# Attention and two-layer MLP on one core: a new setup stage with six kv buffers, and the folded weight product moved from the setup into tile 0

## What was changed

- The ring of kv buffers grows from four to six. `down_full` moves into its last third, so GpSimd begins to scale weights only after all chunks are pooled. The queries of tile 1 are loaded after the last kv chunk, and `w_in1T` after `w_in1`; of the second layer, `w_in2` now comes ahead of `w_out2`.
- Tile 1's scores of key groups 0 to 4 move from between the keys to behind the spread of tile 0's maximum, and between tile 0's attention products; ScalarE copies them out between tile 0's exponentials.
- The 16 `mix` matmuls move from the setup into tile 0, steps 3 to 9 of its first layer.
- Eight subtractions of 128x512 for the low parts of the down weights move from VectorE to GpSimd, and both first casts of queries from VectorE to ScalarE. ScalarE casts the first layer's down weights ahead of `attended_hi(0)`, and two or three pieces of its up weights around `max_to_sbuf`.
- From tile 0's second layer on, nothing is changed.

```diff
 KV_KEYS = 64
-KV_RING = 4
+KV_RING = 6
 DMA = 16
...
     FIRST_SUMS_AT = 4
-
-    W2_HI_AT = {0: 4, 1: 5, 2: 6, 3: 7, 4: 0, 5: 1, 6: 2, 7: 3}
-    W2_LO_AT = {3: 0, 4: 1, 5: 2, 6: 3}
+    MIX_AT = {3: (0, 1, 2), 4: (3, 4, 5), 5: (6, 7), 6: (8, 9), 7: (10, 11), 8: (12, 13), 9: (14, 15)}
+    MIX_SPLIT_AT = 12
+
+    W2_HI_AT = {0: 0, 1: 1, 2: 2, 3: 3, 4: 4, 5: 5, 6: 6, 7: 7}
     WARM_UP = 18
...
         w_raw = [sb(f"w_raw{i}", [P, FF]) for i in range(2)]
-        down_full = sb("down_full", [P, FF])
         kv_full = sb("kv_full", [P, 4, P])
...
-        w_raw2 = kv_raw[:].rearrange("p r k w -> p (r k w)")
+        kv_flat = kv_raw[:].rearrange("p r k w -> p (r k w)")
+        w_raw2, down_full = kv_flat[:, 0:2 * FF], kv_flat[:, 2 * FF:3 * FF]
         w_in1T_sb = g_full[:].rearrange("p r n -> p (r n)")
...
                     sp.dma_start(q0_raw[:], qT[:, 0:TOK]).then_inc(q0_in, DMA)
-                if c == 4:
-                    sp.dma_start(q_raw[:], qT[:, TOK:2 * TOK]).then_inc(q_in, DMA)
+            sp.dma_start(q_raw[:], qT[:, TOK:2 * TOK]).then_inc(q_in, DMA)
             sp.dma_start(w_raw[1][:], w_out1).then_inc(w_in[1], DMA)
+            sp.dma_start(w_raw[0][:], w_in1).then_inc(w_in[0], DMA)
             sp.dma_start(w_in1T_sb, w_in1T).then_inc(w_in[2], DMA)
-            sp.dma_start(w_raw[0][:], w_in1).then_inc(w_in[0], DMA)
             sp.wait_ge(pooled_made, KV_CHUNKS)
+            sp.dma_start(w_raw2[:, 0:FF], w_in2).then_inc(w_in[3], DMA)
             sp.dma_start(w_raw2[:, FF:2 * FF], w_out2).then_inc(w_in[4], DMA)
-            sp.dma_start(w_raw2[:, 0:FF], w_in2).then_inc(w_in[3], DMA)
             load_queries(2)
...
+            def first_down_lo(i):
+                pool.wait_ge(down0_hi_made, i + 1)
+                nc.gpsimd.tensor_tensor(down_lo[0][:, piece(i)], w_raw[1][:, piece(i)], f32(down_hi[0][:, piece(i)]),
+                                        ALU.subtract).then_inc(down0_lo_made, 1)
+
             def queries_lo(u):
...
                                         ALU.subtract).then_inc(up1_lo_made, 1)
+
+            def second_down_lo(i):
+                pool.wait_ge(down1_hi_made, i + 1)
+                nc.gpsimd.tensor_tensor(down_lo[1][:, piece(i)], w_raw2[:, FF + i * PIECE:FF + (i + 1) * PIECE],
+                                        f32(down_hi[1][:, piece(i)]), ALU.subtract).then_inc(down1_lo_made, 1)
...
             nc.gpsimd.tensor_tensor(q0_lo[:], q0_raw[:], f32(q0_hi[:]), ALU.subtract).then_inc(q_split, 1)
-            keys_values_lo(1)
+            for c in range(1, KC):
+                keys_values_lo(c)
             queries_lo(1)
-            for c in range(2, KC):
-                keys_values_lo(c)
+            pool.wait_ge(pooled_made, KV_CHUNKS)
             pool.wait_ge(w_in[1], DMA)
...
                 first_up_lo(i)
-
+            for i in range(PIECES):
+                first_down_lo(i)
             for i in range(PIECES):
                 second_up_lo(i)
+            for i in range(PIECES):
+                second_down_lo(i)
             subtract_max(0)
...
+            def first_queries_hi(u):
+
+                act.wait_ge((q0_in, q_in)[u], DMA)
+                nc.scalar.copy((q0_hi, q_hi)[u][:], (q0_raw, q_raw)[u][:]).then_inc(q_hi_made, 1)
+
             def max_to_sbuf():
...
                         second_hi(W2_HI_AT[f])
+                    if first(t) and f == MIX_SPLIT_AT:
+                        act.wait_ge(mix_mul, 1)
+                        nc.scalar.copy(mix_hi[:], mix_ps).then_inc(mix_hi_made, 1)
                 nc.scalar.activation(warm_out[:], warm[:], ACT.Gelu_apprx_sigmoid)
...
             for c in range(KC):
+                if c == 0:
+                    first_queries_hi(0)
                 keys_values_hi(c)
-                if c == 0:
+                if c == 1:
                     begin_max()
-                else:
-                    scores_to_sbuf(0, c - 1)
+            first_queries_hi(1)
+            first_up_hi(0)
+            first_up_hi(1)
             max_to_sbuf()
+            first_up_hi(2)
             for c in range(KC + 1):
...
                     first_exponentials_hi(c - 1)
+                if c < KC - 1:
+                    scores_to_sbuf(0, c)
                 if c == KC - 2:
-                    first_up_hi(0)
-            for i in range(1, PIECES):
-                first_up_hi(i)
-            first_down_hi(0)
+                    first_up_hi(3)
+            for i in range(PIECES):
+                first_down_hi(i)
             attended_hi(0)
-            first_down_hi(1)
             scores_to_sbuf(0, KC - 1)
-            act.wait_ge(mix_mul, 1)
-            nc.scalar.copy(mix_hi[:], mix_ps).then_inc(mix_hi_made, 1)
             for f in range(LAG):
                 relu_hi(0, f)
-                if f < 2:
-                    first_down_hi(2 + f)
                 second_hi(W2_HI_AT[f])
...
                 dve.wait_ge(q_in, b * DMA + DMA)
-                if not first(b):
-                    dve.wait_ge(scores_done, b * KC)
+                dve.wait_ge(scores_done, b * KC)
                 nc.vector.tensor_copy(q_hi[:], q_raw[:]).then_inc(q_hi_made, 1)
...
-            def first_down_lo(i):
-                dve.wait_ge(down0_hi_made, i + 1)
-                nc.vector.tensor_tensor(down_lo[0][:, piece(i)], w_raw[1][:, piece(i)], f32(down_hi[0][:, piece(i)]),
-                                        ALU.subtract).then_inc(down0_lo_made, 1)
-
-            def second_down_lo(i):
-                dve.wait_ge(down1_hi_made, i + 1)
-                nc.vector.tensor_tensor(down_lo[1][:, piece(i)], w_raw2[:, FF + i * PIECE:FF + (i + 1) * PIECE],
-                                        f32(down_hi[1][:, piece(i)]), ALU.subtract).then_inc(down1_lo_made, 1)
-
             def relu_lo(t, f):
...
                     relu_lo(t, f)
-                    if first(t) and f in W2_LO_AT:
-                        second_down_lo(W2_LO_AT[f])
                     if first(t) and f == FIRST_SUMS_AT:
-                        first_down_lo(PIECES - 1)
                         first_inverse()
+                    if first(t) and f == MIX_SPLIT_AT:
+                        dve.wait_ge(mix_hi_made, 1)
+                        nc.vector.tensor_tensor(mix_lo[:], mix_ps, f32(mix_hi[:]), ALU.subtract).then_inc(mix_split, 1)
                     if score and f == QUERIES_AT:
...
-            first_max_at = {7: 1, 9: 2, 11: 3}
+            first_max_at = {7: 1, 9: 2}
             for c in range(KV_CHUNKS):
...
                 if c == 2:
-                    dve.wait_ge(q0_in, DMA)
-                    nc.vector.tensor_copy(q0_hi[:], q0_raw[:]).then_inc(q_hi_made, 1)
                     dve.wait_ge(alpha_in, DMA)
                     nc.vector.tensor_scalar(one_less[:], alpha_sb[:], -1.0, 1.0, ALU.mult, ALU.add).then_inc(alpha_made, 1)
-                if c == 5:
-                    queries_hi(0)
-                if c == 8:
-                    chunk_max(0, 1)
-                if c == 10:
-                    chunk_max(0, 2)
+            first_chunk_max(KC - 3)
             last_keys_lo()
...
             dve.wait_ge(lines_cleared, 2)
+            chunk_max(0, 1)
+            chunk_max(0, 2)
+            attended_lo(0)
             chunk_max(0, 3)
             chunk_max(0, 4)
-            attended_lo(0)
...
             first_sums_turned()
-            first_down_lo(0)
             relu_lo(0, 0)
             chunk_max(0, 5)
-            dve.wait_ge(mix_hi_made, 1)
-            nc.vector.tensor_tensor(mix_lo[:], mix_ps, f32(mix_hi[:]), ALU.subtract).then_inc(mix_split, 1)
             token_max(0, 0)
             relu_lo(0, 1)
-            first_down_lo(1)
             token_max(0, 1)
...
             token_max(0, 2)
-            first_down_lo(2)
             tile(0, True, True)
...
                     pe.wait_ge(scores_out, b * KC + c)
+                else:
+                    pe.wait_ge(max_row0_made, 1)
                 if first(b) and c == KC - 1:
...
                 if j == 0:
-                    pe.wait_ge(max_row0_made, 1)
                     pe.wait_ge(w_in[2], DMA)
...
                     up(t, 0, f)
+                    for j in MIX_AT.get(f, ()) if first(t) else ():
+                        step = mix(j)
+                        if j == CH - 1:
+                            step.then_inc(mix_mul, 1)
                     down(t, 0, f - LAG)
...
                     first_scores(c - 1)
-                if 1 <= c < KC - 1:
-                    scores(0, c - 1)
             first_scores(KC - 1)
-            scores(0, KC - 2)
...
             pe.wait_ge(col_max_done, 1)
-            pe.wait_ge(scores_out, KC - 1)
             for b in range(BLOCKS):
...
             pe.wait_ge(v_lo_made, KC)
-            for j in range(4):
-                mix(j)
+            scores(0, 0)
             for c in range(4):
                 first_attend(c)
-                for j in range(4 + 3 * c, 7 + 3 * c):
-                    step = mix(j)
```

(2 more changed lines are left out.)

## The computation

```python
# pooled attention: q is (1, 12288, 128), kv is (1, 384, 32, 128), w_sr is (128, 128)
kv_pool = kv.reshape(B, H // 4, 4, W // 4, 4, C).mean(axis=(2, 4))   # 768 keys
k = v = kv_pool.reshape(B, -1, C) @ w_sr
s = (q @ k.transpose(0, 2, 1)) / np.sqrt(C)
a = np.exp(s - s.max(-1, keepdims=True))
a /= a.sum(-1, keepdims=True) + 1e-09
x = (a @ v).reshape(-1, C)
# first MLP, d_ff = 2048: leaky ReLU with a slope alpha for each feature
h = x @ w_in1
y = (np.maximum(h, 0.0) + alpha * np.minimum(h, 0.0)) @ w_out1
# second MLP: sigmoid form of GELU
h = y @ w_in2
out = (h / (1.0 + np.exp(-1.702 * h))) @ w_out2
```

## The kernel as it stood

| what | value |
| --- | --- |
| time, median of 3 runs | 1307.56 us (1307.44 to 1307.89) |
| span of the profiled execution | 1306.1 us (its own time is not listed beside it) |
| TensorE (PE) busy | 1285.0 us, 98% |
| VectorE (DVE) busy | 985.1 us, 75% |
| ScalarE (ACT) busy | 907.2 us, 69% |
| GpSimd (POOL) busy | 408.2 us, 31% |
| chain that ended last | PE 96%, DVE 2% |
| mean granted TensorE clock | 0.994 of full speed |
| first slice of 40 (32.65 us): DMA, PE busy, PEclk | 9 tenths, 6 tenths, 8 tenths |
| HBM read, written | 30.22 MB, 6.39 MB |

### One profiled run, no edit

The page is one execution under the profiler, slowest core; times in us unless marked ns, Lnnn a source line. Parts: engine busy times, 40 slices in busy tenths (PEclk is TensorE's granted clock), DMA queues, the critical chain, the costliest instruction groups (busy, mean ns, idle before and its releaser), DMA issues.

```text
span 1306.1 us, 19641 instructions
## 1 busy us (share of the span) xinstructions
PE 1285.0 (98%) x5642; PEld 1054.6 (81%) x5642; DVE 985.1 (75%) x1746; ACT 907.2 (69%) x1572; POOL 408.2 (31%) x315
## 2 busy tenths in 40 slices
PE   6899999999999999999999999999999999999998
PEld 4678888888888888888888888888888888888886
DVE  6886877868778678687786776777867777778665
ACT  2777777767777777677777766777777767776765
POOL 3644043152240431513405315134053151340400
PEclk8999999999999999999999999999999999999999
DMA  9100001000000010000100100000000000000000
GB/s 347 50 12 31 17 16 32 8 24 24 8 32 16 16 32 8 24 24 8 32 15 17 32 8 24 24 8 32 9 23 30 10 24 24 8 24 8 17 17 9
DMA packets 17935, 36.81 MB, mean 28 GB/s; under 512 B 3456, under 2 KB 3584, under 8 KB 17280
## 3 DMA queue, kind: packets, MB, share of 16 engines
q1 hardware_dynamic: 17632, 36.54, 8.3%
q10 hardware_dynamic: 288, 0.07, 0.0%
HBM read 30.22 MB, written 6.39 MB: 28 GB/s over the span
## 4 chain that ended last, share of the span: by engine, by line
PE 96%; DVE 2%; DMA 0%; ACT 0%; issue 0%; POOL 0%; SPq 0%
PE ps_y L817 14%; PE ps_y L813 14%; PE ps_y L814 14%; PE ps_h L817 13%; PE ps_h L813 13%; PE ps_h L814 13%; PE ps_x L817 2%; PE ps_x L813 2%; PE ps_x L814 2%; PE ps_s L813 2%; PE ps_s L817 2%; PE ps_s L814 2%; DMA kv_raw<-kvT 0%; DVE g_lo L701 0%; DVE down_lo L696 0%
## 5 line engine op out<-in xcount | busy, mean ns | idle before, releaser
L701 DVE SCALAR_TENSOR_TENSOR g_lo<-ps_h,g_hi 128x512 fp32r<-128x512 f32 x384 | 262.3, 689 | 191.2 <-ACT g_hi L498 185.9
L373 POOL TENSOR_TENSOR s_sb<-s_sb,max_sb 128x512 f32<-128x512 f32 x138 | 179.6, 1337 | 682.6 <-DMA max_sb<-max_row 682.6
L502 ACT ACTIVATE g_full<-ps_h 128x512 f32<-128x512 f32 x384 | 229.7, 599 | 189.1 <-PE ps_h L817 178.2
L498 ACT ACTIVATE g_hi<-ps_h 128x512 fp32r<-128x512 f32 x384 | 226.2, 595 | 147.8 <-PE ps_h L817 147.3
L817 PE MATMUL ps_y<-g_lo,down_hi 128*128 128x512 f32 x768 | 299.9, 390 | 2.8 <-DVE g_lo L701 2.7
L814 PE MATMUL ps_y<-g_hi,down_lo 128*128 128x512 f32 x768 | 299.2, 390 | 0.0
L813 PE MATMUL ps_y<-g_hi,down_hi 128*128 128x512 f32 x768 | 299.1, 389 | 0.0
L711 DVE TENSOR_TENSOR g_lo<-g_full,g_hi 128x512 fp32r<-128x512 f32 x384 | 262.9, 690 | 44.0 <-ACT g_hi L506 37.3
L817 PEld LDWEIGHTS ps_y<-g_lo,down_hi 128*128 128x128 f32 x768 | 144.3, 188 | 35.1 <-DVE g_lo L701 5.2
L814 PEld LDWEIGHTS ps_y<-g_hi,down_lo 128*128 128x128 f32 x768 | 144.3, 188 | 30.2
L813 PEld LDWEIGHTS ps_y<-g_hi,down_hi 128*128 128x128 f32 x768 | 144.3, 188 | 30.1
(11 more groups left out here) (166 smaller groups left out, 1716.0 us busy)
## 6 DMA issues: line engine op xcount, KB each, us to landing
kv_raw<-kvT SPq DMA_DIRECT2D x12, 512.0 KB, 5.0
inv_sb<-inv_row SPq DMA_DIRECT2D x24, 256.0 KB, 3.1
outT<-out_sb SPq DMA_DIRECT2D x24, 256.0 KB, 2.0
q_raw<-qT SPq DMA_DIRECT2D x23, 256.0 KB, 2.7
max_sb<-max_row SPq DMA_DIRECT2D x23, 256.0 KB, 3.0
w_raw<-w_out SPq DMA_DIRECT2D x1, 1024.0 KB, 7.7
g_full<-w_in1T SPq DMA_DIRECT2D x1, 1024.0 KB, 9.7
w_raw<-w_in SPq DMA_DIRECT2D x1, 1024.0 KB, 11.7
```

Source lines behind the costliest of these rows:

```text
L373: nc.gpsimd.tensor_tensor(s_sb[:, c, :], s_sb[:, c, :], max_sb[:], ALU.subtract).then_inc(diff_done, 1)
L498: nc.scalar.activation(g_hi[:, f % RING, :], ps_h[:, f % RING, :], ACT.Relu).then_inc(act_done, 1)
L502: nc.scalar.activation(g_full[:, f % RING, :], ps_h[:, f % RING, :], ACT.Gelu_apprx_sigmoid).then_inc(act_done, 1)
L701: nc.vector.scalar_tensor_tensor(g_lo[:, f % RING, :], ps_h[:, f % RING, :], 0.0, f32(g_hi[:, f % RING, :]), ALU.max, ALU.subtract).then_i ...
```

## A guess before measuring

From about 80 us TensorE has no wait worth naming, so only the first 80 us count: 4.4 - 1.5 - 0.2 = 2.7 us faster, 1304.9 us. Predicted 1304.8 us, range 1301.0 to 1308.6.

## Timing with the edit

The kernel now needs 0.71% more time.

The changed kernel takes 1317.02 us, the median of 4 runs (1316.58 to 1317.85), against 1307.72 us before (the three runs named above and a fourth). The ratio is 1.0071, with a 95% interval of 1.0059 to 1.0083: it is 0.7% slower. The profiled execution took 1316.58 us, its span is 1314.8 us, 8.7 us more than the span before.

The account below looks back on a forecast made before the run.

Parts of the forecast that it names:

- The loading gets shorter: Up to the first attention product: transfers at 357 GB/s end sooner, last reduce 6 us earlier, gain about 4.4 us.
- the three terms behind the reduce: Last reduce to first attention product: one score product less (0.7 us), two casts more (1 us), lower clock (1.3 us).
- The score product that went: Between last reduce and first attention product: one score product fewer, a gain of 0.7 us.
- The casts on ScalarE: Between last reduce and first attention product: two casts added ahead of the maximum, a loss of 1 us.
- The attention of tile 0 loses 1.5 us: Attention to first up product: scores replace equally long mix products; ScalarE's 18 operations, 9 us, lose about 1.5 us.
- Tile 0 loses 0.2 us: Tile 0 after attention: 16 mix products cost 3.7 us, fewer waits and less low clock return 3.5 us.
- The low clock: Keys, maximum and attention: in the slower case, TensorE's clock stays at half throughout, costing about 5 us.
- The strongest way to the other side: First 80 us: half clock costs about 5 us, GpSimd 3 us, giving about 1310.5 us; slower by over 0.2% had 0.15.
- GpSimd's queue: Tile 0, slower case: eight more subtractions ahead of tile 1's maximum hold ScalarE, then TensorE, 3 us more.
- The rest of the kernel stays as it was: From about 80 us on: TensorE has no wait worth naming and nothing there changes.

## Looking back

### Why the prediction was wrong

The prediction was 1304.8 us, 0.2% faster, with a range of 1301.0 to 1308.6 us. The time was 1317.02 us, 9.3 us slower than before, outside the range and on the other side. Slower by over 0.2% had been given a chance of 0.15.

**The main cause** is a ring of waits between ScalarE and TensorE that the new order makes in the attention of tile 0. ScalarE copies score c+1 out of PSUM ahead of the cast of exponentials c+1. The copy waits for score product c+1. On TensorE that product stands behind attention product c. Attention product c waits for ScalarE's cast of exponentials c. So cast c leads to attention product c, to score c+1, to its copy, to cast c+1, and no two of them overlap: 3.6 us a turn at full clock and 4.6 us at half, where the work of one turn is about 1.4 us on TensorE at full clock and 1.5 us on ScalarE (the fourth turn, 4.1 us, holds a cast of weights besides). Attention took 23.2 us instead of 10.6 us. With each copy put one pass later in ScalarE's order, and nothing else changed, attention took 13.5 us and the kernel 1306.58 us: 10.4 us of the time hang on the place of that copy.

The Trainium skill, PSUM — Partial Sum Buffer, section Engine vs sequencer instructions, says that ScalarE's queue is strictly first in, first out, and that matmuls start and complete in program order. The trace agrees: five copies stood 10.6 us waiting for scores, and in that time ScalarE ran none of the exponentials behind them.

Step by step:

- **The loading gets shorter: right in size, in part by luck.** Predicted, the last reduce near 21.7 us and a gain of 4.4 us up to attention. Measured, 21.5 us, and attention began 4.74 us earlier (37.04 to 32.30). But the end of the transfers at 357 GB/s was to set the last reduce. They ran at 414 GB/s between 10 and 20 us, VectorE waited for none of them after 8.03 us, and its own reduces, one behind another, ended at 21.5 us. Nor did the three terms behind the reduce come as priced. The score product that went (0.7 us) gained nothing, as 3.4 us lay between the last reduce and the turning of the maximum both before and after. The casts on ScalarE (1 us) cost nothing, as ScalarE still waited 1.9 us behind them for the spread of the maximum. The time came from the half clock in the spread of the maximum (1.9 us instead of 1.2 us) and from the first copy of a score, ahead of the first cast of exponentials (4.1 us from ScalarE's copy of the maximum to attention instead of 3.2 us, and 3.2 us again with the copies one pass later). The three terms were 1.6 us in sum, and the two 1.7 us.
- **The attention of tile 0 loses 1.5 us: this step failed.** It lost 12.6 us. The prediction added up each engine's work (18 operations of about 0.5 us on ScalarE, score products in the place of mix products of the same length) and took the two sums to overlap. It counted ScalarE's copies as work and not as waits. The products that the scores replaced, `mix`, were harmless in the same places, as ScalarE waited for none of them: before the change, it waited for nothing of TensorE's between its copy of the maximum and the last attention product.
- **Tile 0 loses 0.2 us: the difference right, both terms too large.** Measured, 30.6 us before and 30.8 us after, from its first up product to the end of its first layer. Its 16 mix products were to cost 3.7 us and cost about 3.0 us by the starts of their neighbours. The fewer waits and the higher clock were to give back 3.5 us and gave 2.8 us: TensorE's waits for VectorE fell from 2.7 us (0.61 and 2.08) to 1.5 us (0.52 and 0.95), and the granted clock over this stage rose from 0.94 to 1.00, which leaves about 1.6 us to the clock, an estimate. That the two errors of 0.7 us cancelled was luck.
- **The low clock: rightly feared, and the smaller part.** The strongest way to the other side was given as 1310.5 us, from half clock in keys, maximum and attention and from GpSimd's queue. The clock was indeed at 0.53 from 27 to 41 us. With matmuls of zeros to keep TensorE busy the clock was full and the kernel took 1313.03 us, so the low clock was worth 4.0 us by the medians and 5.2 us by the profiled executions, about the 5 us given. How much of the low clock the ring's own idle times brought is not shown. The part that was given to GpSimd's queue did not come: ScalarE waited 1.5 us for its first subtraction in tile 0 (3.7 us before), and TensorE's two waits in that layer were for VectorE.
- **The rest of the kernel stays as it was: nearly.** Behind tile 0's first layer the span is 0.6 us longer than before; that was not taken apart.

The parts do not add up to the whole by simple sums: with the copies one pass later the clock also came back at 35 us instead of 41 us, so the 10.4 us of the ring and the 4.0 us of the clock overlap. That the ring does not need the low clock is shown at full clock, where attention still took 19.6 us.

Nor was the rest of the change the trouble. With tile 1's scores back between the keys, and everything else as changed, the kernel took 1302.41 us, 5.3 us less than before. Six buffers, `mix` in tile 0, the subtractions on GpSimd and the casts and loads moved with them are together a gain of 0.4%; which of them brings how much was not tried. In that kernel attention products followed each other after 1.2 to 1.3 us, at half clock too. The scores between the attention products turn that into a loss of 0.7%. They cost 14.6 us in all, 10.4 us of it by the place of the copy. Of the other 4.2 us, 3.6 us lie in the attention (13.5 us with the copies one pass later, 9.8 us with the scores between the keys); this was not taken apart further.

### What to carry to other kernels

When work of one engine is slotted between another's, adding up each engine's busy time is not enough. Write down, for one turn, what each instruction waits for, and add an edge from each instruction to the one behind it in its own queue; if the edges close a circle that goes through both engines once each turn, the turn takes the sum of both engines' pieces and of what lies between them (here 1.4, 1.5 and 0.7 us, 3.6 us in all), not the larger of the two. A copy out of PSUM that nobody needs soon belongs behind the work that the other engine is waiting for: here one place in the order was worth 10.4 us.

Filler is only as harmless as what its consumer blocks. No engine waited for `mix` between the attention products; ScalarE waited for every score.

A stage that comes out at the predicted length can still have been predicted wrongly. Check the terms and not only their sum: the end of the loading was set by another engine than predicted.

### What the runs showed of the hardware

The granted clock did not follow the busy share of the same stretch. In the changed kernel it was 0.53 from 27 to 41 us with TensorE busy 8.59 of 14 us (61%), and 1.00 from 41 to 50 us with 5.11 of 9 us (57%), and it fell once more, to 0.66, in the five microseconds after 50 us in which TensorE had no idle time:

```profile
50.00:55.00 5.00, 5.00 (x15) 2.77 (x16) 4.90 (x5) 2.29 (x5) 4.77 (x4) 0.66 0.00 0
```

The turns from 41 to 50 us, with waits of 1.7 us in each, came just ahead of this fall. With the scores put back between the keys it was the same: the clock was 1.00 from 27 to 32 us with TensorE busy 1.23 of 5 us, and 0.50 from 32.5 to 35.8 us with TensorE busy throughout. The Trainium skill, TensorE: Matmul & The Clock Gate, section What's actually happening, says that the clock depends on how busy TensorE has been recently, and knows the two levels 1.2 and 2.4 GHz; a clock that lags behind the activity agrees with that.

Small VectorE instructions were slower while GpSimd worked beside them. The three copies of 32x16 in the token maximum took 0.56 us before, with GpSimd idle, and 2.55 us in the changed kernel, with GpSimd's subtractions from 63.48 to 66.19 us beside them:

```profile
63.67 2.55 DVE L640 COPY parts_max<-parts_max 32x16 f32<-32x16 f32 x3
```

```profile
63.48 2.71 POOL L400 TENSOR_TENSOR down_lo<-kv_raw,down_hi 128x512 fp32r<-128x512 f32 x2
```

In the three other kernels they took 1.5 us, beside such subtractions too. Three copies of that shape at 102.31 us of the changed kernel, with GpSimd idle, took 0.56 us again. What makes them slower was not tried here.
